# Routing of the last token groups, first row load, weight pieces and a third block width in an attention and mixture-of-experts kernel

## The chip, the cores and the metric

The kernel runs on one core of one Trainium2 chip. The metric is the device time of one execution in microseconds (us). Before the change it is 1452.48 us, the median of three runs (1450.7 to 1456.26). The engines are named as the profile names them: PE is TensorE, PEld its weight load, ACT is ScalarE, DVE is VectorE, POOL is GpSimd and SP is SyncE; a "q" behind a name (SPq, ACTq, POOLq) is what that engine's sequencer issues, DMAs above all.

## The reference: what is computed

Three layers follow each other, all in float32.

1. Attention in chunks of 64: q, k and v are (8, 8, 576, 64); inside each chunk softmax(q k^T / 8) v. The result is laid out as 4608 tokens of 512.
2. A mixture of 8 experts, each token to the one whose gate logit is largest:

```python
    logits = x @ w_gate
    e_idx = np.argmax(logits, axis=1)
    ...
    gate_w = probs[np.arange(N), e_idx]
    eom = 1.0 / (1.0 + np.exp(-(x @ w_output_gate)))
    ...
    for e in range(E):
        mask = e_idx == e
        ...
        h = np.maximum(x[mask] @ w1[e], 0.0)
        ye = h @ w2[e]
        out[mask] = gate_w[mask, None] * eom[mask, e, None] * ye
```

   w1 is (8, 512, 1024) and w2 is (8, 1024, 512).
3. A dense layer pair: h = x @ w_in (512 by 2048), elu(h), then @ w_out (2048 by 512).

With the inputs given, the eight experts get 566, 220, 784, 522, 704, 384, 688 and 740 tokens.

## The kernel before, in words

**Attention and routing.** The 4608 tokens are 36 tiles of 128 (TILES). A software pipeline written out by hand runs ITERS = 45 iterations on all engines: in iteration `it` PE makes the scores of tile `it` (L883), DVE the row maxima and the shifted scores (L666, L686), ACT the exponentials (L485), and later iterations of the same tile transpose, multiply with v, normalize (x_tok, L705) and multiply with the gates (L935). From iteration 36 on only these later steps are left: this is the drain. The order of the work inside an iteration is the order of the statements in each engine's `iteration(it)`, and the engines meet at semaphores.

Tokens are routed in GROUPS of four tiles, the last two groups of two tiles: ten groups, 0 to 9, ending at tiles 4, 8, ... 32, 34 and 36. For each group, `group_after(it, lag)` tells in which iteration a step is due. DVE finds the one-hot choice (L659 to L700, lag 5). POOL then copies it as bf16 and sums up the output gate's logit (`choose`, L320 to L331). PE ranks the tokens within the group (L920 to L923, lag 6), ACT copies the ranks (L463, lag 7), and POOL adds the running start of each expert's bucket and gets each token's row (`place`, L333 to L343, lag 7). `next_row`, which carries the counts, is updated there. ACT scales the tokens (L500), and POOL writes each tile's tokens to their buckets in DRAM, rows_dram, with one indirect DMA per tile (`scatter`, L345 to L350).

**The table.** When all groups are placed, DVE turns the counts into a table of blocks (L717 to L746): an expert with n tokens gets ceil(n / 400) blocks. Each block is computed 400 wide (WIDE) or 288 wide (NARROW); as many of an expert's first blocks are wide as its count needs. By the counts above the fourteen blocks are 288 288 | 288 | 400 400 | 288 288 | 400 400 | 400 | 400 288 | 400 400.

**The first rows.** POOL waits for the table, reads the count of expert 0 (L375), writes 512 rows of zeros behind its tokens (`fill_behind`, L370 to L373), waits for all scatters, waits for the zeros, and loads the first 512 rows into x_in (L388). For each later expert it loads the rows of the expert's blocks one block ahead of PE, and then writes the zeros behind the next expert's tokens.

**The weights.** They come as a stream of pieces of 512 KB (SP, L259) through a ring of three stage buffers. ACT rounds a piece to its high part (wa_hi, L447), DVE makes the low part (wa_lo, L648), and the stage buffer is free again. The eight pieces of expert 0 are split inside the attention's iterations: `piece_at` puts pieces 0 to 2 at iterations 30 to 32 and pieces 3 to 7 at iterations 36 to 40. The pieces of the following expert replace the old ones during the last block of an expert and the start of the next.

**The experts.** For each block PE transposes x_in (L957), ACT and DVE split the result into xs_hi and xs_lo (L527, L762), and PE multiplies in ten stages f. Up stages (f below 8) give the hidden rows, which ACT and DVE split into h_hi and h_lo (L532, L766); down stages lag two behind. Every product is three matmuls, high with high, high with low and low with high (L947 to L949), so a block has 2 x 8 x 4 x 3 = 192 matmuls of its width. Both widths are in the program, and a branch at each stage takes one of them (L1001). Before the last two stages PE transposes the rows of the next block. The result goes to y_dram.

**The dense layers** run nine tiles of 512 tokens over the sorted rows in the same manner, and POOL writes the output back in the tokens' order.

## Time and profile before

| what | value |
|---|---|
| median of three runs | 1452.48 us (1450.7 to 1456.26) |
| the profiled execution's own time | 1450.64 us |
| its span | 1449.2 us |
| PE busy | 1376.4 us (95%) |
| DVE, ACT, POOL busy | 602.8, 465.3, 170.6 us |
| DMA | 138.56 MB, mean 96 GB/s |

The profiled execution is one of the faster ones; 1.4 us lie outside its span. All rows below count from the start of the span. The span falls into three parts: attention and routing with the table (0 to 188 us), the experts (188 to about 650 us) and the dense layers (the rest). In the page's slices of 36 us PE is full (9 of 9 tenths) from the sixth slice on, and in the fifth, 145 to 181 us, it stands at 1.

### The profile page before, as it was taken

Reading aid. Unit: us, or ns where it says so; the run is one execution under the profiler, and the core shown is the slowest. Engines: PE = TensorE matmul, PEld = TensorE weight load, DVE = VectorE, ACT = ScalarE, POOL = GpSimd, SP = SyncE. Lnnn points to the kernel's source line nnn. Section 1 sums busy time; section 2 is a strip of 40 time slices with the busy share of each in tenths; the row PEclk is TensorE's granted clock in tenths of the full one; section 3 lists DMA queues with packets and bytes.
Section 4 is the critical chain, followed back from the end, with each engine's and each line's share of the span. In section 5 each row is a group of like instructions: output and inputs, shape, how many; then the busy total and the mean of one; then the engine's idle time right before and its main releaser. Section 6 shows DMA issues by size and latency. Waiting matters only on the chain.

```text
span 1449.2 us, 24919 instructions
## 1 busy us (share of the span) xinstructions
PE 1376.4 (95%) x9386; PEld 1227.7 (85%) x9387; DVE 602.8 (42%) x1065; ACT 465.3 (32%) x804; POOL 170.6 (12%) x300
## 2 busy tenths in 40 slices
PE   7998189999999999999999999999999999999996
PEld 6997189999999999998888888888888888888885
DVE  5666335625434535344343433433333343333422
ACT  3666325424433434333122222222122231221321
POOL 1444400000000000006410100101001010000101
PEclk9988589999999999999999999999999999999998
DMA  8887426715344544432010010101001010010000
GB/s 273 277 274 264 162 90 245 243 71 204 116 159 145 188 159 148 148 117 74 1 59 0 24 35 0 58 0 58 0 0 58 0 58 0 14 43 0 29 0 29
DMA packets 46179, 138.56 MB, mean 96 GB/s; under 512 B 6640, under 2 KB 6640, under 8 KB 46128
## 3 DMA queue, kind: packets, MB, share of 16 engines
q1 hardware_dynamic: 17760, 60.86, 12.4%
q0 software_dynamic: 15792, 52.74, 10.4%
q10 hardware_dynamic: 12576, 24.27, 5.1%
q8 instruction: 34, 0.56, 0.2%
q14 instruction: 17, 0.14, 0.0%
HBM read 94.57 MB, written 43.01 MB: 95 GB/s over the span
## 4 chain that ended last, share of the span: by engine, by line
PE 92%; issue 2%; DMA 2%; POOL 1%; DVE 1%; ACT 0%; ACTq 0%; SPq 0%; POOLq 0%; DVEq 0%
PE psum L947 28%; PE psum L949 28%; PE psum L948 28%; PE psum L957 2%; PE psum L935 2%; PE psum L883 2%; PE psum L901 1%; PE psum L894 1%; PE psum L908 1%; DMA stage<-in_w_stream 1%; POOL rows_dram L349 0%; DMA x_in<-rows_dram 0%; DMA rows_dram<-zeros 0%; DMA qk<-in_qk_t 0%; ACT wa_hi L447 0%
## 5 line engine op out<-in xcount | busy, mean ns | idle before, releaser
L611 ACT ACTIVATE elu<-psum 128x512 f32<-128x512 f32 x144 | 86.1, 598 | 551.5 <-PE psum L949 551.5
L830 DVE TENSOR_SCALAR elu<-elu 128x512 f32<-128x512 f32 x144 | 62.1, 432 | 467.4 <-ACT elu L611 467.4
L947 PE MATMUL psum<-wa_hi,h_hi 128*128 128x512 f32 x576 | 225.3, 391 | 0.0
L949 PE MATMUL psum<-wa_hi,h_lo 128*128 128x512 f32 x576 | 224.3, 389 | 0.0
L948 PE MATMUL psum<-wa_lo,h_hi 128*128 128x512 f32 x576 | 224.2, 389 | 0.0
L948 PE MATMUL psum<-xs_lo,wb_hi 128*128 128x512 f32 x576 | 224.1, 389 | 0.0
L949 PE MATMUL psum<-xs_hi,wb_lo 128*128 128x512 f32 x576 | 224.1, 389 | 0.0
L947 PE MATMUL psum<-xs_hi,wb_hi 128*128 128x512 f32 x576 | 224.1, 389 | 0.0
L947 PE MATMUL psum<-xs_hi,wa_hi 128*128 128x400 f32 (+1 forms) x448 | 144.8, 323 | 6.1 <-issue 6.1
L766 DVE SCALAR_TENSOR_TENSOR h_lo<-psum,h_hi 128x512 fp32r<-128x512 f32 x112 | 77.2, 690 | 164.4 <-ACT h_hi L532 164.2
L947 PE MATMUL psum<-h_hi,wa_hi 128*128 128x400 f32 (+1 forms) x448 | 145.1, 324 | 0.1
L949 PE MATMUL psum<-xs_hi,wa_lo 128*128 128x400 f32 (+1 forms) x448 | 144.1, 322 | 0.0
L948 PE MATMUL psum<-xs_lo,wa_hi 128*128 128x400 f32 (+1 forms) x448 | 144.0, 322 | 0.0
L949 PE MATMUL psum<-h_hi,wa_lo 128*128 128x400 f32 (+1 forms) x448 | 143.8, 321 | 0.0
L948 PE MATMUL psum<-h_lo,wa_hi 128*128 128x400 f32 (+1 forms) x448 | 143.8, 321 | 0.0
L947 PEld LDWEIGHTS psum<-wa_hi,h_hi 128*128 128x128 f32 x576 | 108.1, 188 | 26.6 <-issue 3.1
L532 ACT ACTIVATE h_hi<-psum 128x512 fp32r<-128x512 f32 x112 | 66.9, 598 | 196.2 <-PE psum L949 187.7
L949 PEld LDWEIGHTS psum<-wa_hi,h_lo 128*128 128x128 f32 x576 | 108.1, 188 | 22.7
L948 PEld LDWEIGHTS psum<-xs_lo,wb_hi 128*128 128x128 f32 x576 | 108.1, 188 | 22.5
L947 PEld LDWEIGHTS psum<-xs_hi,wb_hi 128*128 128x128 f32 x576 | 108.1, 188 | 22.4
L949 PEld LDWEIGHTS psum<-xs_hi,wb_lo 128*128 128x128 f32 x576 | 108.1, 188 | 22.4
L948 PEld LDWEIGHTS psum<-wa_lo,h_hi 128*128 128x128 f32 x576 | 108.1, 188 | 22.0
(141 smaller groups left out, 1868.6 us busy)
## 6 DMA issues: line engine op xcount, KB each, us to landing
stage<-in_w_stream SPq DMA_DIRECT2D x80, 512.0 KB, 3.5
qk<-in_qk_t SPq DMA_DIRECT2D x36, 512.0 KB, 5.1
x_in<-rows_dram POOLq DMA_DIRECT2D x14, 1024.0 KB, 6.1
y_dram<-y_out ACTq DMA_DIRECT2D x14, 1024.0 KB, 6.3
v_in<-in_v ACTq DMA_DIRECT2D x36, 260.0 KB, 4.3
rows_dram<-zeros POOLq DMA_DIRECT2D x9, 1024.0 KB, 7.5
x_in<-y_dram POOLq DMA_DIRECT2D x8, 1024.0 KB, 5.7
elu<-y_dram POOLq DMA_DIRECT2D x1, 1024.0 KB, 5.7
```

What stands on the lines that cost most here:

```text
L532: act.activation(h_hi[f % 4][:, :], mid[f % 4][:, :], ACT.Relu).then_inc(hi_made, 1)
L611: act.activation(elu_e[f % 2], mid[f % 4][:, :], ACT.Exp).then_inc(e_made, 1)
L766: dve.scalar_tensor_tensor(h_lo[f % 4][:, :], mid[f % 4][:, :], 0.0, h_hi[f % 4][:, :].bitcast(F32), ALU.max, ALU.subtract).then_inc(mid_s ...
L830: dve.tensor_scalar(elu_e[f % 2], elu_e[f % 2], 1.0, -1.0, ALU.min, ALU.add).then_inc(t_made, 1)
L883: last = pe.matmul(s_ps[c * CH:(c + 1) * CH, hh, r, :], s[d, 0, r, c, :], s[d, 1, r, c, :], start=True, stop=True)
L894: last = pe.matmul(o_ps[c * CH:(c + 1) * CH, hh, r, :], pT[n % 2][t, r, c, :], v_in[n % LOADS][t, r, c, :], start=True, stop=True)
L901: last = pe.transpose(x_ps[:, kk, :], x_tok[n % XR][:, kk, :, :].rearrange("p h d -> p (h d)"), ident[:, :])
L935: last = pe.matmul(l_ps[:, n - GROUPS[g][0], :], xT[n % 2][:, kk, :], gates[:, kk, :], start=kk == 0, stop=kk == KC - 1)
L947: pe.matmul(dst, a[0], b[0], start=first, stop=False)
L948: pe.matmul(dst, a[0], b[1], start=False, stop=False)
L949: return pe.matmul(dst, a[1], b[0], start=False, stop=last)
L957: last = pe.transpose(mid[kk][:, t * P:(t + 1) * P], x_in[:, t, kk * P:(kk + 1) * P], ident[:, :])
```

## The change

- Groups 7, 8 and 9 (ON_POOL = 7) are chosen and placed by DVE: new functions `choose` and `place` in its program, called inside its iterations. The sums over eight experts, which POOL makes in three folding steps, are one TENSOR_REDUCE there. `scatter` on POOL now waits for rows_placed as well.
- From iteration 36 on PE multiplies with the gates before it ranks, and no longer after.
- `piece_at` puts pieces 0 to 2 at iterations 36 to 38. Pieces 3 to 7 are split behind the last iteration: on ACT before its wait for the table, on DVE behind the table.
- POOL writes zeros to rows_dram[0:512] at the very start and waits for that. After the scatters it loads the first 512 rows from address 0, and only then waits for the table and fills behind expert 0. Inside the loop over the experts the zeros behind the next expert are now written before the current expert's later blocks are loaded.
- A third width, MIDDLE = 344. The table counts steps of 56 columns instead of wide blocks: two steps make a block 400 wide, a single step left over makes it 344. PE's program holds each stage three times, with a second branch behind the first.

With the counts above the second block of expert 4 (704 tokens) and that of expert 7 (740 tokens) become 344 wide, and the other twelve keep their width.

```diff
-NARROW, WIDE = 288, 400
+NARROW, MIDDLE, WIDE = 288, 344, 400
+STEP = MIDDLE - NARROW
...
+    ON_POOL = len(GROUPS) - 3
...
         def piece_at(it):
-            j = it - (TILES - 6) if it < TILES - 3 else it - TILES + 3
-            return j if it >= TILES - 6 and j < PPE and (j < STAGES) == (it < TILES - 3) else None
+            return it - TILES if TILES <= it < TILES + STAGES else None
...
             def scatter(n):
                 pool.wait_ge(x_scaled_made, n + 1)
+                pool.wait_ge(rows_placed, next(g for g, (_, end) in enumerate(GROUPS) if n < end) + 1)
...
             pool.wait_ge(consts_made, 4)
+            pool.dma_start(rows_dram[0:T3, :].rearrange("(t p) d -> p t d", p=P),
+                           zeros[:, :].unsqueeze(1).to_broadcast([P, T3 // P, DM])).then_inc(fills, 16)
+            pool.wait_ge(fills, 16)
             for it in range(ITERS):
                 g = group_after(it, 5)
-                if g is not None:
+                if g is not None and g < ON_POOL:
                     choose(g)
                 g = group_after(it, 7)
-                if g is not None:
+                if g is not None and g < ON_POOL:
                     place(g)
...
-            pool.wait_ge(table_made, 1)
...
-            fill_behind(0, pool.value_load(table[0:1, 0, COUNT:COUNT + 1], min_val=0, max_val=N))
             for i in range(SCATTERS):
                 pool.wait_ge(scattered[i], 16 * (TILES // SCATTERS))
-
-            with pool.Fori(0, E) as e:
+            pool.dma_start(x_in[:, :, :], rows_dram[0:T3, :].rearrange("(t p) d -> p t d", p=P)).then_inc(rows_loaded, 16)
+            pool.wait_ge(table_made, 1)
+            fill_behind(0, pool.value_load(table[0:1, 0, COUNT:COUNT + 1], min_val=0, max_val=N))
+
+            with pool.Fori(0, E - 1) as e:
                 e = pool.snap(e)
                 first, extra_blocks = expert_table(pool, expert_row(e), (FIRST_BLOCK, EXTRA))
-                filled = pool.snap(e * 16 + 16)
-                with pool.Fori(0, extra_blocks + 1) as i:
-                    waited = pool.snap((first + i) * (KC + FC) + 1)
-                    row = pool.snap(e * BUCKET + position(pool, e, i))
-                    pool.wait_ge(fills, filled)
-                    pool.wait_ge(hi_made, waited)
-                    pool.dma_start(x_in[:, :, :], rows_dram[bass.ds(row, T3), :].rearrange("(t p) d -> p t d", p=P)).then_inc(rows_loaded, 16)
-                following = pool.snap((e + 1) % E)
-                fill_behind(following, expert_table(pool, expert_row(following), (COUNT,))[0])
+                following = pool.snap(e + 1)
+                tokens = expert_table(pool, expert_row(following), (COUNT,))[0]
+                pool.wait_ge(fills, pool.snap(e * 16 + 32))
+                pool.sem_inc(fills_passed, 1)
+                fill_behind(following, tokens)
+                later_rows(e, first, extra_blocks)
+                load_rows(first + extra_blocks + 1, following * BUCKET, e * 16 + 48)
+            later_rows(E - 1, *expert_table(pool, table[0:1, E - 1, :], (FIRST_BLOCK, EXTRA)))
...
             for it in range(ITERS):
                 iteration(it)
+            for j in range(STAGES, PPE):
+                split_hi(16 * (j // STAGES + 1), j % STAGES, wa[0][:, j, :])
...
+            def choose(g):
...
+                dve.tensor_copy(one_hot_b[g % 2][:, 0:k, :], one_hot[:, t0:t1, :]).then_inc(one_hot_b_made, 1)
+                wait(dve, z_made, g)
+                chain.then(dve.tensor_tensor(picked[:, 0:k, :], one_hot[:, t0:t1, :], lg[:, 0:k, E:2 * E], ALU.mult))
+                wait(dve, gate_exps_made, g)
+                dve.tensor_tensor(lowered[:, 0:k, :], lg[:, 0:k, 0:E], top[:, 0:k, :].to_broadcast([P, k, E]), ALU.subtract)
+                dve.tensor_reduce(gate_z[:, 0:k, 0], picked[:, 0:k, :], X_AXIS, ALU.add).then_inc(z_made, 1)
+            def place(g):
...
+                chain.then(dve.tensor_tensor(row_at[:, 0:k, :], ranks[:, 0:k, :], next_row[:, :, :].to_broadcast([P, k, E]), ALU.add))
+                dve.tensor_tensor(next_row[:, :, :], ranks[:, GROUP:GROUP + 1, :], next_row[:, :, :], ALU.add)
+                chain.then(dve.tensor_tensor(placed[:, 0:k, :], one_hot[:, t0:t1, :], row_at[:, 0:k, :], ALU.mult))
+                chain.then(dve.tensor_reduce(bucket_row[:, t0:t1], placed[:, 0:k, :], X_AXIS, ALU.add))
+                dve.tensor_copy(bucket_u[:, t0:t1], bucket_row[:, t0:t1]).then_inc(rows_placed, 1)
...
             dve.wait_ge(table_made, 1)
+            for j in range(STAGES, PPE):
+                split_lo(j + 1, j % STAGES, wa[0][:, j, :], wa[1][:, j, :])
...
+                if it < TILES:
+                    rank(it)
+                    route(it)
+                else:
+                    route(it)
+                    rank(it)
...
                     for f in range(FC + 2):
                         if f == FC:
                             transpose_rows(b + 1)
-                        with pe.If(i < wides):
+                        with pe.If_lt(second_step, steps_at):
                             stage(f, WIDE)
                         with pe.Else():
-                            stage(f, NARROW)
+                            with pe.If_eq(second_step, steps_at):
+                                stage(f, MIDDLE)
+                            with pe.Else():
+                                stage(f, NARROW)
```

The order in which the instructions stand shows three places. A row is line, operation, what it writes and reads, and the size. First DVE at the last group's turn and up to the table; in the program before:

```order
L700 TENSOR_TENSOR one_hot<-candidates,winner 128x16
L648 TENSOR_TENSOR wa_lo<-stage,wa_hi 128x1024
L663 TENSOR_REDUCE exp_sum<-exps 128x2
L672 TENSOR_SCALAR exp_sum<-exp_sum 128x2
L682 SCALAR_TENSOR_TENSOR exp_sum<-gate_exp,exp_sum 128x2
L694 RECIPROCAL scale_at<-exp_sum 128x2
L718 TENSOR_TENSOR count_e<-next_row,bucket_base 128x8
```

and in the changed one, where L678 to L683 are `choose` and L690 to L694 are `place`:

```order
L748 TENSOR_TENSOR one_hot<-candidates,winner 128x16
L678 CAST one_hot_b<-one_hot 128x16
L680 TENSOR_TENSOR picked<-one_hot,logits 128x16
L682 TENSOR_TENSOR lowered<-logits,top 128x16
L683 TENSOR_REDUCE gate_z<-picked 128x2
L690 TENSOR_TENSOR row_at<-ranks,next_row 128x16
L691 TENSOR_TENSOR next_row<-ranks,next_row 128x8
L692 TENSOR_TENSOR placed<-one_hot,row_at 128x16
L693 TENSOR_REDUCE bucket_row<-placed 128x2
L694 CAST bucket_u<-bucket_row 128x2
L711 TENSOR_REDUCE exp_sum<-exps 128x2
L720 TENSOR_SCALAR exp_sum<-exp_sum 128x2
```

Nine small instructions came between the one-hot choice and the exponentials' sum, and the weight piece that stood there (wa_lo) is gone.

Second, DVE between the table and the first block's rows; before:

```order
L745 CAST table<-wide_e 128x8
L747 TENSOR_TENSOR shift_e<-offset_e,bucket_base 128x8
L748 TENSOR_TENSOR moved<-one_hot,shift_e 128x288
L749 TENSOR_REDUCE moved_sum<-moved 128x36
L750 TENSOR_TENSOR sorted_row<-moved_sum,bucket_row 128x36
L762 TENSOR_TENSOR xs_lo<-psum,xs_hi 128x512 x4
```

and in the changed program:

```order
L795 CAST table<-steps_e 128x8
L797 TENSOR_TENSOR shift_e<-offset_e,bucket_base 128x8
L798 TENSOR_TENSOR moved<-one_hot,shift_e 128x288
L799 TENSOR_REDUCE moved_sum<-moved 128x36
L800 TENSOR_TENSOR sorted_row<-moved_sum,bucket_row 128x36
L670 TENSOR_TENSOR wa_lo<-stage,wa_hi 128x1024 x5
L814 TENSOR_TENSOR xs_lo<-psum,xs_hi 128x512 x4
```

Five weight pieces now stand between the table and the first block's low parts.

Third, POOL from the last scatters on; before (the rows left out between are its last `place`):

```order
L342 CAST bucket_u<-bucket_row 128x2
L349 DMA rows_dram<-x_tok,bucket_u 40960x512 x2
L375 TENSOR_LOAD table
L375 ISA x2
L372 ISA
L372 DMA rows_dram<-zeros 128x4x512
```

and in the changed program:

```order
L344 CAST bucket_u<-bucket_row 128x4
L352 DMA rows_dram<-x_tok,bucket_u 40960x512 x12
L396 DMA x_in<-rows_dram 128x4x512
L398 TENSOR_LOAD table
L398 ISA x2
L376 ISA
L376 DMA rows_dram<-zeros 128x4x512
```

Twelve scatters follow each other with no routing between them, and the load of the first rows stands ahead of the table and of the zeros.

## Rows read from the trace of the kernel before

**Rows 1.** The page, busy time of each engine.

```profile
PE 1376.4 (95%) x9386; PEld 1227.7 (85%) x9387; DVE 602.8 (42%) x1065; ACT 465.3 (32%) x804; POOL 170.6 (12%) x300
```

**Rows 2.** The chain of waits, PE's part, transposes by block: start us, us, what.

```profile
211.54 1.75 PE psum L957 x16
238.57 1.75 PE psum L957 x16
...
303.50 1.75 PE psum L957 x16
339.81 1.75 PE psum L957 x16
...
369.46 1.75 PE psum L957 x16
```

**Rows 3.** The timeline, scores of tiles 29, 31 and 35: start us, us, instruction.

```profile
107.69 0.69 PE L883 MATMUL psum<-qk 64*64 64x64 f32 x32
...
114.20 0.86 PE L883 MATMUL psum<-qk 64*64 64x64 f32 x29
...
136.64 0.69 PE L883 MATMUL psum<-qk 64*64 64x64 f32 x32
```

**Rows 4.** The timeline, the first weight piece on ACT and DVE.

```profile
117.30 1.06 ACT L447 ACTIVATE wa_hi<-stage 128x1024 fp32r<-128x1024 f32 x1 [1.40 <-DMA stage<-in_w_stream]
...
118.39 1.23 DVE L648 TENSOR_TENSOR wa_lo<-stage,wa_hi 128x1024 fp32r<-128x1024 f32 x1 [3.85 <-ACT wa_hi L447]
```

**Rows 5.** Windows: length, busy us of PE, PEld, DVE, ACT, POOL, PE clock, DMA share, GB/s.

```profile
108.00:124.00 16.00, 12.18 (x319) 11.46 (x311) 8.60 (x22) 9.83 (x20) 6.28 (x18) 0.93 1.02 387
```

**Rows 6.** The chain of waits, an instruction stall in the attention, 50 to 57 us.

```profile
50.17 0.63 PE psum L883 x32
...
51.13 1.91 issue
...
56.63 1.06 PE psum L883 x32
```

**Rows 7.** The timeline, from the last group's choice to the end of the table.

```profile
156.53 0.17 DVE L700 TENSOR_TENSOR one_hot<-candidates,winner 128x16 f32<-128x16 f32 x1
...
159.57 0.19 POOL L329 CAST one_hot_b<-one_hot 128x16 bf16<-128x16 f32 x1
...
167.16 0.17 DVE L718 TENSOR_TENSOR count_e<-next_row,bucket_base 128x8 f32<-128x8 f32 x1 [5.25 <-POOL bucket_u L342]
...
169.01 0.98 POOL L349 DMA_INDIRECT rows_dram<-x_tok,bucket_u  x1 [0.30 <-issue]
...
171.34 0.17 DVE L745 CAST table<-wide_e 128x8 int32<-128x8 f32 x1
...
172.58 0.20 DVE L750 TENSOR_TENSOR sorted_row<-moved_sum,bucket_row 128x36 uint32<-128x36 f32 x1
```

**Rows 8.** The chain of waits, from the table to the first expert.

```profile
173.06 4.69 DMA rows_dram<-zeros
...
178.65 6.04 DMA x_in<-rows_dram
...
184.78 3.65 PE psum L957 x16
```

**Rows 9.** DMAs of the weight pieces, 96 to 190 us: time from issue to landing.

```profile
DMA to landing us min/median/max: 3.5/5.1/8.8
```

**Rows 10.** What PE waited for: us in total, times, longest us.

```profile
PE psum L947 <- issue: 6.1, 7, 1.2
```

**Rows 11.** DMA queues from 210 to 640 us: packets, MB, share.

```profile
q1 hardware_dynamic: 9504, 34.61, 23.7%
q0 software_dynamic: 5520, 21.24, 14.5%
q10 hardware_dynamic: 6864, 13.63, 9.3%
q14 instruction: 4, 0.03, 0.0%
```

117 lines of the change are left out of this document (73 added, 44 removed).

## The prediction

> **What bounds the kernel now.** I read the page's busy times first, then the chain of waits, then the timeline of the stretches where the chain leaves PE. PE is busy 95% of the span [rows 1]; outside the attention and the drain the chain runs on PE alone but for short gaps. So only three things can pay: fewer columns in PE's matmuls, a shorter attention stretch, and a shorter gap between the attention and the first expert. The change touches all three.
>
> **Width of two blocks.** The transposes of the next block's rows stand at the same place of every block, so the distance of two sets is one block. A second block of its expert that is 288 wide takes 238.57 - 211.54 = 27.03 us, one 400 wide 339.81 - 303.50 = 36.31 us [rows 2]. The difference, 9.28 us, is for 112 columns in 192 matmuls, 0.43 ns a column, which is about one column per cycle of the 2.4 GHz level. A width of 344 lies in the middle: 31.67 us, 4.64 us less. Two blocks change (704 and 740 tokens), both second blocks: **9.3 us**. All of it is on the path, since ACT and DVE have under half of the time to do there [rows 1]. Bounds: 8.9, if the time were not quite straight between the widths, and 9.3.
>
> The third variant adds a compare and branch to each of ten stages in the eight blocks that are not 400 wide. The kernel before branches once a stage already, and PE's whole idle time for issue ahead of these matmuls is 6.1 us in seven places, the starts of experts [rows 10]. So a branch inside a block is hidden behind matmuls that are queued; I charge **0.5 us**, between 0 and 1. The Trainium skill ("Advanced Engine Details and Errata", Control Flow Timing) puts a compare and branch at about 108 ns; by that figure, an estimate for 80 of them with nothing to hide them would be 8.6 us, and the one branch per stage that is there already shows no such sum in the trace.
>
> **Attention without pieces.** Pieces 0 to 2 leave iterations 30 to 32. Two undisturbed iterations, one of them with a group's ranks, take 114.20 - 107.69 = 6.51 us; the four iterations from there to the last scores take 136.64 - 114.20 = 22.44 us [rows 3]. At the undisturbed pace they would take 13.0, so 9.4 us hang on the pieces. The timeline shows how: ACT waits 1.40 us for the first piece's DMA, its high part takes 1.06, DVE stands 3.85 us until it can make the low part (1.23 us), and only then comes the next tile's row maximum [rows 4]. The same three slots of the drain, iterations 36 to 38, held pieces 3 to 5 before and hold 0 to 2 now: no difference.
>
> Not all 9.4 us come back. From 108 to 124 us the DMA engines are full, share 1.02 at 387 GB/s [rows 5], and they will be again, because the first three pieces are still loaded at tiles 33 to 35. A PE that runs ahead asks for its instructions and tiles sooner. What that can do is seen at 51.13: PE stands 1.91 us for issue, and the iteration takes 56.63 - 50.17 = 6.46 us, about 3.2 over the 3.3 of its neighbours by [rows 3]; the next is slow as well [rows 6], so some 5 us for one stall. With one such stall 4 us are left, with none 9.4. I take **7 us**.
>
> **The drain.** On the chain, the last group's choice is ready on DVE at 156.53 + 0.17, but POOL copies it at 159.57, since its four scatters stand in front; its last placing waits behind two more scatters, and DVE starts the table at 167.16 [rows 7]. With DVE doing both, my walk through the engines' orders goes so, in the clock of the kernel before: choice about 156.7, copy right behind it, ranks on PE to 157.1, on ACT to 158.8, placing (five small instructions of 0.17 to 0.25 us) to 160.0, then the exponentials' sum: table begun at 160.7, 6.5 us sooner, and ready at 165.1 instead of 171.5. The scatters are then POOL's only work: four for group 7 from 150.7, the last two behind the last tokens' scale, at 161.2 and 162.5.
>
> **The first rows.** Before, the table at 171.5 was followed by a read of the count, the zeros (4.69 us), their wait, and the load (6.04 us); PE's transposes began at 184.78 and ended at 188.4 [rows 8], where the first expert's matmuls begin. Now the load needs the scatters alone: issued at about 165.6 after the last scatter has landed, here at 171.7 to 173, 12 us sooner. The zeros behind expert 0 go behind it in the same queue and cost nothing. The early zeros at the start are 1 MB while POOL has nothing to do; I count 0, at most 1 us.
>
> **What is late next** is DVE. Behind the table it finishes the sorted rows, 172.58 + 0.2 before, 1.2 us after the table's last column [rows 7], that is at about 166.5, and then makes five low parts before the first rows': pieces 3, 4 and 5 lie ready, 3 x 1.23 us [rows 4] to 170.3. The stage buffer of piece 6 is free only after piece 3, at about 167.8. Its DMA takes 3.5 to 8.8 us [rows 9], beside the rows' load; with 4.5 it lands at 172.3, piece 7 at 173.6. Add 1.06 on ACT and 1.23 on DVE: low part 7 ends at about 176, ACT's first xs_hi at 175.3, and the first xs_lo (0.7) at 176.9. The first matmul stands at about 176.9 instead of 188.4: **11.5 us**. With 8.8 us per DMA it would be 181, 7.5 us; with 3.5, 13.
>
> **Zeros earlier inside the experts.** The interval into the 288-wide block that begins expert 3 is 369.46 - 339.81 = 29.65 us, 2.6 over the other 288-wide block [rows 2]: rows, zeros, results and pieces meet there. The zeros now go a block earlier. Between 0 and 2 us; I take **0.5**, as pieces and results still meet.
>
> **Sum.** 9.3 - 0.5 + 7 + 11.5 + 0.5 = 27.8 us. The profiled execution took 1450.64, so 1422.8, and I forecast 1423. The median of the runs shown is 1452.48, 1.8 above the profiled one; a median of the new kernel may lie as much above, which the range covers.
>
> **Rivals.**
>
> 1. *The attention gives nothing.* The full DMA engines, not the pieces, set the pace after 114 us. For it: share 1.02 [rows 5]. Against it: DVE's wait is named, for ACT's high part [rows 4], and the three pieces of iterations 36 to 38 are not loaded in that stretch any more. The 7 us go: 1430.
> 2. *The weights behind the table take the gain.* Pieces 6 and 7 are slow beside rows and zeros: 7.5 us or less instead of 11.5, and 1 to 3 us more if ACT's high parts wait too. 1429.
> 3. *PE's loop over the experts no longer stays loaded; on the other side.* The body grows by half. From 210 to 640 us there is no packet of q8, one of the two instruction queues, only four of q14 [rows 11], so fourteen turns run on what was loaded once. If a body half as long again doesn't stay, each turn must fetch at its jump back, and once or more where it skips variants. The nearest row for a wait on instructions is 1.91 us [rows 6]: 14 turns x 2 waits x 1.91 = 53 us against 28 gained, 1476. It decides as soon as there is more than one wait a turn; with one, the result is 1450. The Trainium skill ("Runtime: NRT & Kernel Launch", Instruction fetch mechanics) says that a taken branch whose target is outside the current two-page window forces a fetch, and gives PE 128 KiB. The first of these would already have cost the kernel before at every turn, which the absence of q8 packets speaks against; the second leaves room for the longer body.
>
> **How the numbers follow.** Forecast 0.80, rival 1 0.08, rival 2 0.05, rival 3 0.07 (0.05 of it slower than before). The forecast's own ends: gains of 4 + 7.5 + 8.9 - 1 = 19.4 and 9.4 + 13 + 9.3 + 2 = 33.7, that is 1431 and 1417, plus up to 2 for the median. Both ends together are unlikely, and rivals 1 and 2 lie inside, so the range is 1415 to 1436. About 0.5%, 7 us, is what a measurement of this kernel can tell from no change: faster than that in the forecast and in rivals 1 and 2 (0.92 with the misses of these cases), within it 0.03, slower 0.05.
>
> **What would show it.** In the changed kernel's profile: two fewer blocks at 36.3 us and two at about 31.7; matmuls 128x344. The last scores near 127 to 131 us instead of 136.64. DVE and not POOL ahead of the table, which begins some 13 us sooner. The x_in load issued before the zeros. Ahead of the first expert's matmul the chain on wa_lo and a stage DMA, no longer on x_in, with the matmul near 170 us. No q8 packets inside the experts after the first block. The prediction is wrong if PE shows issue waits inside the experts' turns, if the first matmul stands later than 180 us, or if the four last iterations of the attention still take over 20 us.

## The result: 21 us faster, 7 us short of the forecast

| | before | after |
|---|---|---|
| median of the timed runs, us | 1451.59 (4 runs, 1446.92 to 1456.26) | 1430.37 (4 runs, 1426.33 to 1430.74) |
| profiled execution, us | 1450.64 | 1430.74 |
| its span, us | 1449.2 | 1429.3 |
| its mean PE clock, share of full speed | 0.972 | 0.979 |

The ratio is 0.9847, with a 95% interval of 0.9817 to 0.9876: a gain of 1.2 to 1.8%. The prediction said 1423 us, range 1415 to 1436. So direction and range hold, and the gain is 21 us instead of 28. Two executions of the kernel before and one of experiment 3 took 2328 to 3505 us, and no median or interval here counts them.

The page of the changed kernel, its busy times (answering to [rows 1]):

```profile
PE 1364.7 (95%) x9386; PEld 1216.7 (85%) x9387; DVE 605.9 (42%) x1092; ACT 464.9 (33%) x804; POOL 160.4 (11%) x261
```

PE lost 11.7 us of work with the same number of matmuls. DVE has 27 instructions more and POOL 39 fewer, which is the routing that moved. The page says nothing yet on where the rest of the gain is. For that the two spans are cut at the same events:

| stretch, us | before | after | gain | forecast |
|---|---|---|---|---|
| start to the scores of tile 29 | 107.69 | 112.10 | -4.4 | 0 |
| from there to the last scores (tile 35) | 28.95 | 21.48 | 7.5 | 7 |
| last scores to the first instruction of the table | 30.52 | 20.90 | 9.6 | 6.5 |
| table's first instruction to the first expert matmul | 21.24 | 19.74 | 1.5 | 5.0 |
| first matmul to the transposes for the second block | 23.14 | 25.02 | -1.9 | 0 |
| intervals with a 344-wide block, and the ones behind them | | | 8.5 | 9.3 - 0.5 |
| the other blocks (third -1.35, sixth +0.4) | | | -1.0 | 0.5 |
| sum | | | 19.8 | 27.8 |

The last two lines come from the starts of the transposes, as [rows 2] did, and 0.8 us at the very end is counted with the width. The chain of waits of the changed kernel, PE's part (start us, us, what):

```profile
199.24 1.75 PE psum L1019 x16
226.26 1.75 PE psum L1019 x16
...
236.45 6.68 DMA stage<-in_w_stream
...
256.10 1.75 PE psum L1019 x16
...
421.70 1.75 PE psum L1019 x16
454.27 1.75 PE psum L1019 x16
```

The 288-wide block still takes 27.02 us. The interval at 421.70, which was 36.31, is 32.57 now; the one behind it fell from 37.1 to 36.8, because the transposes stand two stages before the end of a block, so that the last two stages of the narrower block fall into the next interval. The third interval, 28.5 before, is 29.84, and the chain has a wait for a weight piece in it that it did not have.

The last iterations of the attention, scores of tiles 29, 31 and 35 in the timeline, answering to [rows 3] (the scores' line is L966 now):

```profile
112.10 0.69 PE L966 MATMUL psum<-qk 64*64 64x64 f32 x32
...
118.48 0.44 PE L966 MATMUL psum<-qk 64*64 64x64 f32 x10
119.12 0.51 PE L966 MATMUL psum<-qk 64*64 64x64 f32 x19 [0.19 <-issue]
...
124.13 0.35 PE L977 MATMUL psum<-v_in,pT 64*64 64x65 f32 x9 [1.19 <-issue]
...
133.58 0.69 PE L966 MATMUL psum<-qk 64*64 64x64 f32 x32
```

From tile 31 to tile 35 it takes 133.58 - 118.48 = 15.10 us, where it took 22.44. PE is held only by short waits for instructions, 0.19 and 1.19 us here and a third of 0.77 us at 130 us. The two windows of this stretch, before and after (length, busy us of PE, PEld, DVE, ACT, POOL, PE clock, DMA share, GB/s):

```profile
114.20:136.64 22.44, 17.45 (x336) 16.55 (x335) 13.38 (x33) 12.69 (x24) 6.64 (x17) 0.77 0.78 287
```

```profile
118.48:133.58 15.10, 12.95 (x335) 12.15 (x334) 9.89 (x30) 9.27 (x21) 6.68 (x17) 1.00 0.78 286
```

The matmuls are the same. Of the 7.3 us, 4.5 are PE's busy time, which fell as its clock rose from 0.77 to 1.00, and 2.8 are idle time. The DMA share is 0.78 in both.

The timeline from the table on, answering to [rows 7] and [rows 8]:

```profile
154.48 0.15 DVE L768 TENSOR_TENSOR count_e<-next_row,bucket_base 128x8 f32<-128x8 f32 x1
...
160.25 0.81 POOL L396 DMA_DIRECT2D x_in<-rows_dram  x1 [2.41 <-DMA rows_dram<-x_tok,bucket_u]
...
160.63 3.50 DVE L670 TENSOR_TENSOR wa_lo<-stage,wa_hi 128x1024 fp32r<-128x1024 f32 x3
161.73 0.80 POOL L376 DMA_DIRECT2D rows_dram<-zeros  x1 [0.67 <-issue]
...
166.53 3.54 PE L1019 MATMUL psum<-ident,x_in 128*128 128x128 f32 x16 [14.58 <-DMA x_in<-rows_dram]
168.53 1.06 ACT L467 ACTIVATE wa_hi<-stage 128x1024 fp32r<-128x1024 f32 x1 [9.76 <-DMA stage<-in_w_stream]
...
174.22 0.58 PE L1009 MATMUL psum<-xs_hi,wa_hi 128*128 128x288 f32 x1 [4.15 <-DVE xs_lo L814]
```

The rows' load is on its way before the zeros. PE's transposes are done at 170.1 us, and PE then waits 4.15 us more. ACT had stood 9.76 us for a piece of weights: what was the rows' path is the weights' path now. The chain of waits gives the same in its own words (behind these two pieces come the high part, the low part and the first xs_lo, to 174.09):

```profile
160.63 2.37 DVE wa_lo L670 x2
...
163.02 8.12 DMA stage<-in_w_stream
```

That is the sequence the prediction named, with one number off: 8.12 us for the DMA where 4.5 was taken. A window of it, columns as above, shows that the DMA engines were full, and the next two what the wait did to PE:

```profile
168.00:172.00 4.00, 2.08 (x11) 1.78 (x9) 1.23 (x1) 1.89 (x2) 0.00 (x0) 0.77 1.02 421
...
176.00:180.00 4.00, 4.00 (x19) 4.00 (x18) 0.69 (x1) 0.60 (x1) 0.25 (x1) 0.50 1.00 378
180.00:184.00 4.00, 4.00 (x32) 4.00 (x31) 1.38 (x2) 1.20 (x2) 0.00 (x0) 0.99 0.61 226
```

Here the rows (1 MB), the zeros (1 MB, 11.2 us to landing) and weight pieces, each asked for when a low part has freed a stage buffer (0.5 MB each), are under way together. After the 4.15 us wait PE starts at the 1.2 GHz level (0.50), with 19 matmuls in 4 us, and has the 2.4 GHz level only from 180 on, with 32.

### The profile page after: what moved, and what is told of

It is laid out like the page before. It is cut to its first block, busy times and chain, and to the rows that moved or that the text cites. A ratio compares the mean times of both kernels' runs of the same rounds, so it can differ in the third digit from the quotient of the medians.

```text
span 1429.3 us, 24956 instructions
## 1 busy us (share of the span) xinstructions
PE 1364.7 (95%) x9386; PEld 1216.7 (85%) x9387; DVE 605.9 (42%) x1092; ACT 464.9 (33%) x804; POOL 160.4 (11%) x261
## 4 chain that ended last, share of the span: by engine, by line
PE 94%; issue 2%; DVE 2%; DMA 1%; ACT 1%; POOL 0%; ACTq 0%; SPq 0%; DVEq 0%; POOLq 0%
PE psum L1009 28%; PE psum L1011 28%; PE psum L1010 28%; PE psum L966 2%; PE psum L953 2%; PE psum L1019 2%; PE psum L984 2%; PE psum L977 1%; PE psum L991 1%; DMA stage<-in_w_stream 1%; DMA qk<-in_qk_t 0%; DVE wa_lo L670 0%; ACT wa_hi L467 0%; POOL out L455 0%; ACT x_tok L520 0%
## 5 line engine op out<-in xcount | busy, mean ns | idle before, releaser
L1009 PE MATMUL psum<-xs_hi,wa_hi 128*128 128x288 f32 (+2 forms) x448 | 144.3, 322 | 11.0 <-issue 6.9
L1009 PE MATMUL psum<-h_hi,wa_hi 128*128 128x288 f32 (+2 forms) x448 | 143.8, 321 | 0.8 <-DVE h_lo L818 0.8
L1010 PE MATMUL psum<-xs_lo,wa_hi 128*128 128x288 f32 (+2 forms) x448 | 143.5, 320 | 0.0
L1011 PE MATMUL psum<-xs_hi,wa_lo 128*128 128x288 f32 (+2 forms) x448 | 143.5, 320 | 0.0
L1011 PE MATMUL psum<-h_hi,wa_lo 128*128 128x288 f32 (+2 forms) x448 | 142.4, 318 | 0.0
L1010 PE MATMUL psum<-h_lo,wa_hi 128*128 128x288 f32 (+2 forms) x448 | 142.3, 318 | 0.0
L1009 PEld LDWEIGHTS psum<-wa_hi,h_hi 128*128 128x128 f32 x576 | 108.1, 188 | 26.5 <-issue 3.1
L1011 PEld LDWEIGHTS psum<-xs_hi,wb_lo 128*128 128x128 f32 x576 | 108.2, 188 | 22.5
L1011 PEld LDWEIGHTS psum<-wa_hi,h_lo 128*128 128x128 f32 x576 | 108.1, 188 | 22.6
L1009 PEld LDWEIGHTS psum<-xs_hi,wb_hi 128*128 128x128 f32 x576 | 108.2, 188 | 22.4
L1010 PEld LDWEIGHTS psum<-xs_lo,wb_hi 128*128 128x128 f32 x576 | 108.1, 188 | 22.4
L1010 PEld LDWEIGHTS psum<-wa_lo,h_hi 128*128 128x128 f32 x576 | 108.2, 188 | 21.9
```

The source lines that it names most:

```text
L1009: pe.matmul(dst, a[0], b[0], start=first, stop=False)
L1010: pe.matmul(dst, a[0], b[1], start=False, stop=False)
L1011: return pe.matmul(dst, a[1], b[0], start=False, stop=last)
```

## The experiments

Ten kernels, each timed beside the kernel before. Runs of one kernel differ by up to 14 us from lowest to highest, and the longer ones tend to have the lower mean PE clock: the 12 runs of the first experiment go from a span of 1437.0 us at clock 0.977 to 1451.0 at 0.969. So the medians tell 3 to 5 us apart at best, and small terms are read from the stretches of the traces, of which there is one for each kernel. For all of them, in us from the starts of instructions in the timeline (the last column therefore differs by 0.2 from the chain's 23.14 and 25.02):

| kernel | ratio to before, 95% | to tile 29 | 31 to 35 | last scores to table | table to first matmul | on to the next transposes |
|---|---|---|---|---|---|---|
| before | | 107.7 | 22.4 | 30.5 | 21.2 | 23.0 |
| after | 0.9817 to 0.9876 | 112.1 | 15.1 | 20.9 | 19.7 | 24.9 |
| 1 width alone | 0.9945 to 0.9990 | 108.5 | 21.5 | 30.5 | 21.3 | 23.0 |
| 2 middle computed at 400 | 0.9900 to 0.9956 | 104.1 | 15.5 | 20.9 | 20.0 | 24.6 |
| 3 zeros behind the pieces | 0.9839 to 0.9897 | 108.5 | 15.2 | 21.2 | 19.2 | 22.6 |
| 4 routing all on POOL | 0.9921 to 0.9964 | 111.0 | 17.7 | 30.7 | 19.7 | 24.7 |
| 5 no early zeros | 0.9821 to 0.9882 | 111.6 | 17.7 | 21.2 | 20.2 | 23.0 |
| 6 five pieces in the drain | 0.9828 to 0.9881 | 115.0 | 17.2 | 24.1 | 16.5 | 22.6 |
| 7 pieces at their old places | 0.9843 to 0.9908 | 110.8 | 21.8 | 24.1 | 16.5 | 23.0 |
| 8 five pieces, zeros late | 0.9805 to 0.9871 | 106.1 | 18.1 | 24.1 | 17.9 | 23.7 |
| 9 four pieces, zeros late | 0.9808 to 0.9868 | 104.5 | 22.5 | 24.5 | 16.2 | 24.0 |

### 1. The width alone, in the kernel before

Only the table of widths, and PE's branch:

```diff
-                        with pe.If(i < wides):
+                        with pe.If_lt(second_step, steps_at):
...
-                            stage(f, NARROW)
+                            with pe.If_eq(second_step, steps_at):
+                                stage(f, MIDDLE)
+                            with pe.Else():
+                                stage(f, NARROW)
```

> The kernel before with the third width and nothing else of the change. Theory (the width pays in full and the third variant costs next to nothing): two blocks at 31.7 us instead of 36.3, 9.2 us less, so about 1442 against 1451. Rival (the longer loop body or the second branch costs PE time): under 6 us less, with issue waits of PE ahead of the matmuls of the experts well above the 6.1 us in seven places of before.

The median is 1445.72, 4.8 us under that of the kernel before beside it (1450.52), with an interval of 1.5 to 8 us. That alone is less than the 9.2 expected and would suit the rival; the trace decides. The span of the profiled execution is 8.2 us shorter (1441.0), and PE's waits for issue ahead of these matmuls are 6.8 us in seven places, where they were 6.1. The chain of waits, transposes of four blocks:

```profile
433.09 1.75 PE psum L959 x16
465.67 1.75 PE psum L959 x16
...
604.17 1.75 PE psum L959 x16
636.74 1.75 PE psum L959 x16
```

Two intervals of 32.58 and 32.57 where 36.3 stood, 3.7 us each, and the rest of each block's saving, 0.3 to 0.5, in the interval behind it. The stretches ahead of the experts are as before, each within 0.9 us, and the first matmul starts at 188.22 instead of 188.40 us. So the width and its branches are worth some 8 us in the trace.

### 2. The middle width computed at 400, in the changed kernel

```diff
                             with pe.If_eq(second_step, steps_at):
-                                stage(f, MIDDLE)
+                                stage(f, WIDE)
```

> The changed kernel, but its middle variant computes 400 columns: same program length and branches, no columns saved. Theory: 9 us slower than the changed kernel, about 1439, with the intervals of experts 4 and 7 back at 36.3. Rival (the changed kernel's loss against the forecast lies in the third variant): within 5 us of the changed kernel.

The median is 1439.46, 9.1 us above the changed kernel's (and 9.5 above experiment 3, which ran on the same chip); both 344 intervals are 36.3 again. The width is worth about 9 us from this side. PE keeps all three variants of the body here, and its waits for issue are 6.5 us in seven places. What the longer body costs is seen against the kernel before, where the sum was 6.1: under 1 us. How long PE stood for instructions in the changed kernel from 210 to 640 us (us in total, times, longest), answering to [rows 10], and the instruction queues there, answering to [rows 11]:

```profile
PE psum L1009 <- issue: 6.9, 7, 1.5
...
q14 instruction: 4, 0.03, 0.0%
q8 instruction: 1, 0.02, 0.0%
```

Seven waits as before, 6.9 us instead of 6.1, and in fourteen turns the same four packets of q14 and one of q8, where the prediction said none. The rival of code that no longer stays loaded falls. The Trainium skill ("Runtime: NRT & Kernel Launch", Instruction fetch mechanics) says that a taken branch outside the current two-page window forces a fetch; five packets on both queues in fourteen turns, with branches over whole variants at each stage, speak against that for this loop.

### 3. The zeros behind the first expert held back until the pieces are split

```diff
             pool.wait_ge(table_made, 1)
+            pool.wait_ge(piece_split, PPE)
             fill_behind(0, pool.value_load(table[0:1, 0, COUNT:COUNT + 1], min_val=0, max_val=N))
```

> The changed kernel, but POOL writes the zeros behind expert 0 (and with them those behind expert 1) only when all eight pieces of expert 0 are split. Theory (the zeros slow pieces 6 and 7, and PE's clock falls in the wait): the last piece lands 3 to 4 us sooner, about 5 us instead of 8 after its issue, the first matmul of the experts comes 3 to 5 us sooner, and PE's clock is back at 2.4 GHz earlier; 1426 or less. Rival (row load and ring of stage buffers alone set that time): piece 7 lands after 7 to 8 us as before, and the time is that of the changed kernel, 1430.

The chain of waits ahead of the first matmul:

```profile
159.53 7.17 DMA stage<-in_w_stream
```

The DMA of the last piece is 7.17 us instead of 8.12, and table to first matmul 19.2 instead of 19.7. So the first matmul came 0.5 us sooner, not the 3 to 5 expected: the piece took 7 us beside the rows and other pieces too, and it can be asked for only when DVE has freed its stage buffer.

This trace differs from the changed kernel's in a second thing, which does not come from the late zeros: POOL issued its last scatter 3.9 us behind the table's first instruction instead of 2.4, and the rows' load took 8.0 us instead of 6.2. Experiment 5, with the zeros where they were, has the same (4.1 and 8.5 us), and its last piece took 9.7 us. Experiments 6 and 8 below differ in the zeros alone, and the second piece asked for behind the table takes 8.8 us in the one and 6.1 in the other. So the zeros slow a piece by 1 to 2.7 us, and 0.5 to 1 us of it reached the first matmul.

The rest of the gain is in the clock: matmuls follow the transposes here after 0.4 us, as the rows are late (the transposes begin 15.4 us behind the table's first instruction, 12.0 in the changed kernel), and the stretch on to the next transposes takes 22.6 instead of 24.9. Windows of this kernel, same columns as above:

```profile
168.00:172.00 4.00, 3.60 (x23) 3.38 (x21) 3.44 (x5) 2.08 (x4) 0.80 (x1) 0.79 0.49 163
172.00:176.00 4.00, 3.88 (x29) 3.65 (x29) 1.38 (x2) 1.36 (x3) 0.00 (x0) 1.00 0.73 278
```

PE's clock rises near the end of the transposes (0.79, and 0.77 in the same stretch of the changed kernel), and here, where only 0.4 us of waiting stands behind them, it stays up. From the last scores to the second block's transposes it is 63.0 us against 65.5. In the medians this does not show: 1430.01 and 1430.37, intervals overlapping.

### 4. The last three groups routed on POOL again

```diff
-    ON_POOL = len(GROUPS) - 3
+    ON_POOL = len(GROUPS)
```

> The changed kernel with all ten groups routed on POOL. Theory (the drain's chain ran over POOL's scatters): from the last scores to the first instruction of the table 27 to 31 us instead of 20.9, and the time 6 to 10 us above the changed kernel, about 1438. Rival (the drain was shortened by moving pieces out of iterations 39 and 40 and by PE's order alone): the table starts within 3 us of the changed kernel's, and the time is within 3 us.

The median is 1442.5, ratio 0.9942: more than half of the change's gain is gone. The last scores to the table take 30.7 us, as before the change (30.5). POOL's timeline:

```profile
162.90 0.98 POOL L352 DMA_INDIRECT rows_dram<-x_tok,bucket_u  x1 [0.30 <-issue]
163.91 0.23 POOL L340 TENSOR_TENSOR row_at<-ranks,next_row 128x16 f32<-128x16 f32 x1
...
165.72 0.17 DVE L768 TENSOR_TENSOR count_e<-next_row,bucket_base 128x8 f32<-128x8 f32 x1 [5.58 <-POOL bucket_u L344]
```

The placing stands behind scatters again, and DVE waits 5.58 us ahead of the table. That the move works through the scatters in front is shown; it is the largest single part. In the medians the loss is 12 us, more than the 6 to 10 expected. The 9.8 us of this stretch are not all the move's, though. With routing on POOL the stretch is as long without pieces in iterations 39 and 40 as before with them (30.7 and 30.5), and so PE's new order alone gives nothing either. With routing on DVE and the pieces back in these iterations (experiment 7 below) it is 24.1. So the move alone is worth 6.4 us, as forecast (6.5), and taking the two pieces out is worth 3.2 more, but only together with it. What PE's new order adds to the 6.4 was not tried.

### 5. Without the early zeros

The first load is taken from rows filled as before by one DMA less:

```diff
-            pool.dma_start(rows_dram[0:T3, :].rearrange("(t p) d -> p t d", p=P),
-                           zeros[:, :].unsqueeze(1).to_broadcast([P, T3 // P, DM])).then_inc(fills, 16)
-            pool.wait_ge(fills, 16)
...
-                load_rows(first + extra_blocks + 1, following * BUCKET, e * 16 + 48)
+                load_rows(first + extra_blocks + 1, following * BUCKET, e * 16 + 32)
```

> The changed kernel without the zeros at the start (expert 0 has 566 tokens, so all 512 rows of the first load are written by the scatters). Theory (the early zeros cost only the start of the first tile, and the stalls for instructions in the attention come with or without them): first scores 0.7 us sooner, the scores of tile 29 anywhere between 104 and 112 us, the time within 2 us of the changed kernel. Rival (the early megabyte pushes the attention's loads back): tile 29 at 105 us or less and 3 to 5 us gained.

The time to tile 29 is 111.6 against 112.1, the median 1431.16 against 1430.37: the early zeros cost nothing that shows. One trace could not exclude 4 us, as this time spreads by 11 us. But experiments 2, 3, 8 and 9 have the early zeros too and reached tile 29 between 104.1 and 108.5 us, so the zeros are not what makes this execution of the changed kernel 4.4 us later there than the kernel before. The first scores begin at 6.81 us, as they do within 0.1 us in every other experiment up to 9; only this one execution of the changed kernel has 7.43.

### 6 and 7. More pieces in the drain; the pieces at their old places

Experiment 6 puts five pieces into the drain's iterations and leaves three behind the table. Experiment 7 restores the old rule, three pieces in iterations 30 to 32 and five in the drain, and keeps everything else.

```diff
-            return it - TILES if TILES <= it < TILES + STAGES else None
+            return it - TILES if TILES <= it < TILES + 5 else None
...
-            for j in range(STAGES, PPE):
+            for j in range(5, PPE):
```

> The changed kernel with pieces 3 and 4 at iterations 39 and 40 too, so three pieces are left behind the table. Theory (what is late after the table is the ring: pieces 6 to 8 are asked for only when piece 3 is split, and then share the DMA engines with the first rows): pieces 6 and 7 land before the table is ready, the first matmul follows PE's transposes at once, table to first matmul 15 to 16.5 us instead of 19.7, PE's clock does not fall again (2 us more), while DVE starts the table up to 2.5 us later: 3 to 5 us gained, about 1426. Rival (any piece put into the drain costs there what it saves behind): within 1 us of the changed kernel.

> The changed kernel with all eight pieces where the kernel before has them (iterations 30 to 32 and 36 to 40). Theory (three pieces in the running attention cost 7 us): from the scores of tile 31 to those of tile 35 about 22 us instead of 15.2, but table to first matmul 15 to 16 us instead of 19.7, since no piece is left behind the table; together 1 to 4 us slower than the changed kernel, about 1433. Rival (the DMA engines set that stretch): 17 us or less between the two tiles.

Tile 31 to tile 35 takes 21.8 us with the pieces at their old places, as in the two other kernels that have them there (22.4 and 21.5), at a mean PE clock of 0.68 to 0.77 in the three. So the rival with the DMA engines, which asked for 17 us or less, falls. Without them it is 15.1 to 15.5 in three traces (clock 1.00, 1.00 and 0.89) and 17.2 to 18.1 in four, each with one wait of 1.7 to 2.3 us for instructions and a clock of 0.80 to 0.81; experiment 9 has 22.5, with one such wait of 3.10 us and a clock of 0.63. (Experiment 2 has a wait of 1.74 us as well, and its clock stayed at 1.00.) The gain is 4 to 7 us in seven of eight traces and none in the eighth, 4.6 us on average. In the last iterations before the table, pieces cost: last scores to table is 24.1 in experiments 6 and 7, against 20.9 to 21.2 with none in iterations 39 and 40. Table to first matmul is 16.5 in both, 3.2 us less, so what the pieces cost ahead of the table they give back behind it. The chain of experiment 6 shows that the weights are ready there and the rows are the path again:

```profile
168.41 6.58 DMA x_in<-rows_dram
```

The medians are 1431.71 and 1433.88. The gain expected of experiment 6 did not come. By the medians, moving the pieces out of the attention is worth 2 to 3.5 us of the whole change, which is within what they can tell apart and less than it brings in the attention.

### 8 and 9. Both together, for a better version

Experiment 8 is 6 with the late zeros of 3, experiment 9 the same with four pieces in the drain.

> Five pieces in the drain and the zeros behind expert 0 written only when all eight pieces are split. Theory: the first rows' load is then alone on the DMA engines and takes 6.0 us instead of 6 to 8; table to first matmul about 15 us; 4 to 6 us below the changed kernel, about 1425, the fastest of all. Rival: nothing beyond five pieces in the drain alone, since the load of the rows goes ahead of the zeros in the same queue.

> Four pieces in the drain (iterations 36 to 39), four behind the table, and late zeros. Between the two layouts measured: theory (piece 3 split early lets piece 6 land before the rows' load, and piece 7 is asked for 1.2 us sooner): last scores to the table 22 to 23 us (20.9 with three pieces, 24.1 with five), table to first matmul about 17 us, last scores to the second block's transposes 62 to 63 us, at most 1 us better than the best so far (63.0), the time about 1427. Rival (the row load sets the end of this stretch in all layouts): 63 to 64 us, no better.

The medians are 1427.6 and 1429.48, the ratios 0.9838 in both with intervals that cover the changed kernel's 0.9847. From the last scores to the second block's transposes the two take 65.8 and 64.7 us, not less than experiment 3 with 63.0, so both expectations missed, and so did the rival of experiment 9. In experiment 8 the rows' load is 5.98 us, as expected, but PE waits 2.06 us between transposes and matmuls, where experiment 6 has 0.33; in experiment 9 the last group's choice comes 21.4 us behind the last scores. Why is open in both. No version is shown to beat the changed kernel.

### 10. Fewer bytes to load in the attention

From tile 4 on an eighth of the values is loaded; the kernel computes something else, so the counts of the experts differ too, and only the stretch of the attention is read.

```diff
+                    if n < LOADS:
...
+                    else:
+                        act.dma_start(v_in[n % LOADS][:, 0, 0, :], v_1[n][:, 0:V1]).then_inc(v_loaded[n % LOADS], 16)
```

> The changed kernel with only an eighth of each tile's values loaded from tile 4 on, so the attention's result and the counts of the experts are others; only the attention stretch is read, up to the scores of tile 29. A quarter of that stretch's DMA bytes is gone. Theory (PE's waits for instructions come when the DMA engines are full, and each lets PE's clock fall for one to three iterations, which makes tile 29 come at 104 to 115 us): at most one issue wait over 1 us, mean clock 0.98 or more, tile 29 at 103 us or sooner. Rival (the waits belong to the length of the code and not to the DMA load): four to eight issue waits as in the other runs, clock 0.87 to 0.95, tile 29 at 104 us or later.

This one asks why the start to tile 29, where nearly nothing was changed, differs by 11 us among the traces. One window from 7 us to tile 29, of the kernel before, the changed kernel, experiment 6 (the latest) and experiment 10, in this order:

```profile
7.00:107.70 100.70, 93.50 (x2279) 88.55 (x2275) 67.72 (x189) 58.93 (x124) 32.73 (x87) 0.92 0.85 279
```

```profile
7.00:112.10 105.10, 94.43 (x2278) 89.19 (x2278) 67.64 (x189) 59.02 (x124) 33.97 (x88) 0.92 0.84 282
```

```profile
7.00:115.00 108.00, 98.42 (x2280) 93.03 (x2276) 68.30 (x189) 59.44 (x124) 35.56 (x93) 0.87 0.83 277
```

```profile
7.00:99.90 92.90, 87.31 (x2278) 82.56 (x2278) 67.68 (x189) 58.52 (x124) 33.71 (x88) 1.00 0.77 252
```

PE's work is the same, some 2280 matmuls, while its clock goes from 0.87 to 1.00 and the end from 115.0 to 99.9. But the clock alone is not what fewer bytes changed. Experiment 9 loads all of them and has a clock of 1.00 as well:

```profile
7.00:104.48 97.48, 86.94 (x2278) 81.48 (x2273) 67.71 (x189) 58.41 (x124) 33.99 (x88) 1.00 0.89 301
```

It ends at 104.5, with PE busy for 86.9 us and idle for 10.5; experiment 10 has 87.3 and 5.6. So two things add up. PE's busy time goes with its clock and runs from 86.9 to 98.4 us in the eleven traces with all bytes. Its idle time is 7.2 to 10.7 us in them and 5.6 in experiment 10. Between the kernel before and the changed kernel the clock is the same, 0.92: of the 4.4 us between them 0.9 are busy and 3.5 idle time.

How a wait and the clock can hang together is seen in one place of the changed kernel, its chain of waits and then its windows:

```profile
99.26 1.65 issue
```

```profile
96.00:99.00 3.00, 3.00 (x83) 2.96 (x81) 1.86 (x6) 1.91 (x6) 0.96 (x6) 1.00 0.98 337
99.00:103.00 4.00, 2.35 (x38) 2.14 (x30) 2.31 (x8) 0.60 (x1) 1.22 (x6) 0.82 0.95 381
103.00:108.00 5.00, 5.00 (x81) 4.84 (x80) 2.24 (x6) 2.75 (x5) 2.02 (x2) 0.50 0.44 129
```

PE waits 1.65 us for instructions while the DMA engines are at 0.95 to 0.98, and behind the wait it works 5 us at the 1.2 GHz level: 81 matmuls take 5 us, where 83 took 3 us ahead of it. Not every wait of that length does this. In the same trace the clock stays at 1.00 behind a wait of 1.28 us that ends at 52.4, and in experiment 9 behind one of 1.73 us that ends at 24.3. What decides it, no run here shows. What PE waited for ahead of tile 29 (us in total, times, longest), first in the changed kernel, then in experiment 10:

```profile
PE psum L977 <- issue: 3.3, 3, 1.6
PE psum L966 <- issue: 3.3, 2, 2.7
...
PE psum L984 <- issue: 1.3, 1, 1.3
```

```profile
PE psum L980 <- issue: 2.3, 3, 1.1
...
PE psum L969 <- issue: 0.3, 1, 0.3
```

It is 7.9 us in six waits against 2.6 in four; the eleven traces with all bytes have 4.8 to 8.1 us. The expectation is met in its numbers (two waits of 1.0 to 1.1 us, clock 1.00, tile 29 at 99.9). That fuller DMA engines make those waits longer is what this supports, and 99.9 and 2.6 lie outside what eleven traces gave; still it is one execution with fewer bytes. That they bring the clock down it does not show, since experiment 9 kept it up with all of them.

## Why the prediction was right in direction and 7 us too good

**Start to tile 29, not in the sum: -4.4 us.** The forecast took this stretch as equal. It is not equal even where the work is: eleven traces, of eleven kernels that differ little in this stretch, lie between 104.1 and 115.0 us, at clocks 1.00 to 0.87. The kernel before was drawn at 107.7 and the changed one at 112.1, at the same clock and with 3.5 us more of idle time. A figure taken from one execution carries this, and the comparison of two profiled executions can only be understood with it. It is taken as spread, not as an effect of the change: on average the nine kernels with most of the change reach tile 29 at 109.3 us, the two without it at 108.1, and both lie well inside the spread. The failing step is that the sum was set against one execution and that nothing was set aside for this but 2 us on the median.

**Attention without pieces: forecast 7, measured 7.3.** From tile 31 to 35, 22.44 to 15.10. The mechanism, DVE standing for ACT's high part ahead of the next tile's maximum [rows 4], holds: experiment 7 brings the 21.8 us back. The step did not see that most of the gain would come through PE's clock: by the two windows shown with the result, 4.5 of the 7.3 us are busy time of the same matmuls, at a clock of 0.77 before and 1.00 now.

That 7 and 7.3 agree is partly luck. The prediction left 4 us with one stall for instructions and 9.4 with none. Four traces have one stall, of 1.7 to 2.3 us, and gain 4 to 5 us; the changed kernel's trace has only short ones and gained 7.3. The average of the eight traces without pieces is 17.4 us against 21.9 in the three with them, 4.6 us. The first rival, that full DMA engines set the pace [rows 5], falls by experiment 7; the DMA share is 0.78 before and after. What the step left out besides is in experiments 6 and 7: a part of this comes out as pieces that have to be made behind the table.

**The drain to the table: forecast 6.5, measured 9.6.** The term was under-sized, though the walk itself was good. The walk through the engines kept the old distance from the last scores to the last group's choice, 156.70 - 136.64 = 20.1 us [rows 3, 7], and let only what follows it come sooner. The choice itself came sooner too:

```profile
151.21 0.17 DVE L748 TENSOR_TENSOR one_hot<-candidates,winner 128x16 f32<-128x16 f32 x1
...
153.03 0.18 DVE L690 TENSOR_TENSOR row_at<-ranks,next_row 128x16 f32<-128x16 f32 x1 [1.07 <-ACT ranks L483]
```

That is 151.38 - 133.58 = 17.8 us behind the last scores, 2.3 less, and from the choice to the table it is 3.1 us where the walk had 4.0. Both have their cause in two pieces, of iterations 39 and 40, that stand no longer in ACT's and DVE's way ahead of the table: with them back (experiments 6 and 7) it is 19.9 and 4.2 us, together 24.1, which is what the walk gave. The prediction held the slots 36 to 38 against each other and forgot these two.

**Behind the table: forecast 5, measured 1.5.** The step that failed is the piece's DMA at 4.5 us, with 8.8 named as the upper end [rows 9]; measured 8.12 in the chain, with the stage DMAs from 150 to 176 us at 7.0 us in the median. By the prediction's own second figure the term of the drain would have been 7.5 us for both parts. Experiments 6 and 7, which leave fewer pieces or none behind the table, take 16.5 us there, where the walk had 16.2. Rival 2, that the weights behind the table take the gain, is right in its mechanism here, though the gain of the drain as a whole is 11.1 us and not 7.5: the 3.1 us more ahead of the table cover what was lost behind it. So the first expert's matmul stands at 174.22 instead of near 170 for the 4.4 us of the start, while the misses behind it cancel. That these two miss in opposite directions is no chance: the two pieces that are no longer in the way ahead of the table are among the five behind it, and experiment 6, which puts two back, loses 3.2 us there and regains 3.2 here.

**PE's clock behind the wait, not in the sum: -1.9 us.** The kernel before went from transposes into matmuls with no gap, and still had 0.74 of the clock in the first 4 us. Its row and the one behind it:

```profile
188.00:192.00 4.00, 4.00 (x23) 3.66 (x23) 1.80 (x4) 1.40 (x3) 1.34 (x2) 0.74 0.12 28
192.00:196.00 4.00, 4.00 (x33) 4.00 (x32) 1.74 (x3) 1.19 (x2) 0.17 (x1) 1.00 0.97 368
```

The changed one waits 4.15 us between them and starts at 0.50. Experiments 2 and 4 wait 4.2 and 3.9 us there as well, and in all three the stretch takes 24.6 to 24.9 us. Where the gap is 0.9 us or less it takes 22.6 to 23.0 in six traces, experiment 3 among them; the exception is experiment 9, which after 0.6 us still works 4 us at the 1.2 GHz level and takes 24.0. Experiment 8, with 2.1 us, takes 23.7. So a wait of some 4 us behind the transposes cost about 2 us more than its length, and those ahead of them did not.

**Zeros a block earlier: forecast +0.5, measured -1.0.** The sixth interval fell by 0.4, as thought. The third rose by 1.35 us, with ACT 4.92 us behind a piece's DMA:

```profile
243.22 1.06 ACT L467 ACTIVATE wa_hi<-stage 128x1024 fp32r<-128x1024 f32 x1 [4.92 <-DMA stage<-in_w_stream]
```

In the kernel before and in experiment 1 the longest such wait there is 2.05 and 1.70 us, in all kernels with the new order of zeros 4.5 to 4.9, experiments 3 and 5 among them, so neither the early zeros nor the time of the first ones matters. That it is the zeros of the second expert, moved a block ahead into this stretch, is argued from what else was changed there and not shown: it was not tried by itself.

**Width and branches: forecast 9.3 - 0.5, measured 8.2 to 8.5.** Experiment 1 has it alone. Of the 0.43 ns a column and the 0.5 for the branches neither is shown wrong; 0.3 to 0.6 us are missing, within what the intervals behind the two blocks can tell. Branches and the longer body cost under 1 us, as the prediction had it, and the third rival, with its 53 us, falls.

Summed up by these terms: -4.4 of spread, +0.5 attention, +3.1 ahead of the table, -3.5 behind it, -1.9 clock, -1.5 zeros, -0.3 width make -8.0, which is the distance from 27.8 to 19.8. The start alone is over half of it. In the medians, where spread averages out in part, the gain is 21.2, with an interval of 18 to 27 us. If the start and the attention are taken at the averages of the traces instead (-1.2, and 4.6 instead of 7.3), the same terms make 20 us; that is an estimate from few traces. By it the miss would lie in the attention's 7 us, in the piece's DMA and in the clock behind the wait, with the drain making up for part of them.

## What to carry to other kernels

When a wait is removed, walk on from the next one with the transfers that will then run at once, and take a DMA's time from the crowded end of its rows. A wait ahead of PE's main work can cost its length and then PE's clock: here 4.15 us of waiting brought 1.9 us more behind it. So look at the granted clock behind each wait that you add or remove, and, where there is a choice, prefer one ahead of lesser PE work. Before trusting a term of a few microseconds, look how far the same stretch differs between executions in which it was not changed. And when one experiment takes a single part back, its loss is that part's worth beside the others: 9.8 us here, of which 3.2 needed a second part as well.

## What the runs showed of the hardware that was not expected

The same attention code, some 2280 matmuls, ended between 104.1 and 115.0 us in eleven traces, and PE's mean clock of the stretch was between 1.00 and 0.87. Behind one wait of 1.65 us for instructions, PE worked 5 us at the 1.2 GHz level, so such a wait can cost more than its own length; behind another of 1.73 us (experiment 9) the clock stayed at 1.00.

A loop body of three variants, about half as long again as before, ran fourteen times with one packet on the instruction queue q8 and four on q14. And with rows, zeros and other pieces in flight, at 421 GB/s and a share of 1.02, a 0.5 MB piece took 8.12 us, where the quickest one before took 3.5 [rows 9].
